# Two parts of the experts ahead of the late rows, and the last eight tiles routed as one group

### What is the reference?

```python
f = 1 / (1 + exp(-f_logit))                       # B, H, S, D = 4, 8, 768, 48
for t in range(S):                                # gated linear attention
    state = f[:, :, t, :, None] * state + einsum('bhd,bhe->bhde', k[:, :, t], v[:, :, t])
    y[:, :, t] = einsum('bhd,bhde->bhe', q[:, :, t], state)
x = y.transpose(0, 2, 1, 3).reshape(3072, 384)
noisy = x @ w_gate + log1p(exp(x @ w_noise)) * noise     # 8 experts
top2, top2_w = two best of noisy, softmax of the two
for e in range(8):                                # each token goes to two experts, F = 1024
    out[mask] += top2_w[mask] * (relu(x[mask] @ w1[e]) @ w2[e])
h = out @ w_in                                    # 384 x 2048
result = (h - tanh(h)) @ w_out                    # 2048 x 384
```

### What does the change do?

The tiles are routed in groups of 6, 6, 4 and 8, the last after attention. The parts are reordered: the first parts of experts 0 and 1, both of rows of the first 16 tiles alone, come first, then their second parts. Part 1's rows are loaded and transposed within part 0, and the two parts run as 16 steps on end; the branch and the load of the next rows come after them. Expert 1's weights are split in eight pieces by ScalarE and VectorE in the steps of part 0; GpSimd begins with expert 2. Expert 0's weights are split earlier, in tiles 16 to 22. The results of part 0 wait for the late scatters. The output tile `d_out` no longer shares room with the kept rows. The diff, without the rare branches:

```diff
-GROUPS = (6, 6, 4, 4, 4)
+GROUPS = (6, 6, 4, 8)
...
-FIRST_AT = {7: (0,), 13: (1,), 17: (2,), 21: (3,)}
-SECOND_AT = {8: (0,), 14: (1,), 18: (2,), 21: (3,)}
-RANKS_AT = {10: (0,), 16: (1,), 19: (2,), 22: (3,)}
-PLACES_AT = {10: (0,), 16: (1,), 20: (2,), 22: (3,)}
-ROWS_AT = {11: (0,), 16: (1,), 20: (2,), 22: (3,)}
+FIRST_AT = {7: (0,), 13: (1,), 17: (2,)}
+SECOND_AT = {8: (0,), 14: (1,), 18: (2,)}
+RANKS_AT = {10: (0,), 16: (1,), 19: (2,)}
+PLACES_AT = {10: (0,), 16: (1,), 20: (2,)}
+ROWS_AT = {11: (0,), 16: (1,), 20: (2,)}
 FLAG_AT = 22
-FIRST_W_HIGH = {20: 0, 21: 1}
-FIRST_W_LOW = {21: (0,), 22: (1,), 23: (2,)}
+FIRST_W_HIGH = {16: (0,), 18: (1,), 19: (2,), 20: (3,)}
+FIRST_W_LOW = {20: (0,), 21: (1, 2), 22: (3,)}
...
-PARTS = [(e, off, n) for e in range(E) for off, n in zip((0, PIECES[0]), PIECES)]
+ROOMS = list(zip((0, PIECES[0]), PIECES))
+PARTS = [(e, *room) for room in ROOMS for e in range(2)] + [(e, *room) for e in range(2, E) for room in ROOMS]
+EARLY_PARTS = 2
+EARLY_STEPS = EARLY_PARTS * FK
+SECOND_ROWS_AT = 2
...
+        rows_rest = sb("rows_rest", [P, NT * D - (2 * 2 * DK + 4) * TB])
         d_out = sb("d_out", [P, TILES, D])
...
             load_rows(0)
+            sp.wait_ge(kv_ps, keyed_before(NT))
+            load_rows(1)
...
-            load_rows(1)
...
-            pool.wait_ge(xg_in[0], 32)
             for j in range(2):
                 pool.wait_ge(first_split, 2 * j + 2)
                 load(1, j)
+            for i in range(EARLY_PARTS):
+                pool.wait_ge(xg_in[i], 32)
             scatter(LAST, LAST)
+            for j in range(2):
+                pool.wait_ge(second_split, 4 * j + 4)
+                load(2, j)
...
-            for j in range(2):
-                split(1, 1, j)
             for e in range(2, E + 1):
-                pool.wait_ge(m_y_ps, M_FIRST[2 * (e - 1)])
+                pool.wait_ge(m_y_ps, M_FIRST[parts_to(e - 2)])
...
-                if i in FIRST_W_HIGH:
-                    first_w_high(FIRST_W_HIGH[i])
+                for n in FIRST_W_HIGH.get(i, ()):
+                    first_w_high(n)
...
-            def first_w_high(j):
+            def first_w_high(n):
+                j, half = divmod(n, 2)
                 act.wait_ge(raw_in[j], 16)
-                nc.scalar.activation(slots[:, j * WCOLS:(j + 1) * WCOLS], raw_w[:, j, :], ACT.Copy
-                                     ).then_inc(first_hi, 1)
+                nc.scalar.activation(slots[:, n * WCOLS // 2:(n + 1) * WCOLS // 2],
+                                     raw_w[:, j, half * WCOLS // 2:(half + 1) * WCOLS // 2], ACT.Copy).then_inc(first_hi, 1)
+
+            def second_w_high(n):
+                j, quarter = divmod(n, 4)
+                act.wait_ge(raw_in[j], 32)
+                act.wait_ge(y_ps, NT)
+                at = SLOT + n * WCOLS // 4
+                nc.scalar.activation(slots[:, at:at + WCOLS // 4],
+                                     raw_w[:, j, quarter * WCOLS // 4:(quarter + 1) * WCOLS // 4], ACT.Copy
+                                     ).then_inc(second_hi, 1)
...
-            for c in range(FK):
-                m_h_high(c)
-                if c == 2:
-                    route_exp(LAST, LAST)
+            for s in range(EARLY_STEPS):
+                i, c = divmod(s, FK)
+                m_h_high(s)
+                if i == 0:
+                    second_w_high(c)
+                    if c == 2:
+                        route_exp(LAST, LAST)
+                    if 0 <= c - SECOND_ROWS_AT - 1 < M_TILES[1]:
+                        m_x_high(1, c - SECOND_ROWS_AT - 1)
+                elif c == 1:
+                    act.wait_ge(scattered_late, 2 * (NT - GROUP_AT[EARLY + 1]) * 16)
+                    m_results(0)
...
+                    elif off == 0 and e == 1:
+                        pe.wait_ge(second_split, 4)
...
-            for c in range(FK):
-                if c == RANKS_STEP:
+            for s in range(EARLY_STEPS - 1):
+                if s == RANKS_STEP:
                     ranks(LAST, LAST, pDX[0]).then_inc(rank_ps, 1)
-                if c + 2 < FK:
-                    m_up_chunk(c + 2)
-                m_down_chunk(c)
+                if 0 <= s - SECOND_ROWS_AT < M_TILES[1]:
+                    if s == SECOND_ROWS_AT:
+                        pe.wait_ge(route_step, steps_before(LAST) + 17)
+                    m_rows(1, s - SECOND_ROWS_AT)
+                if s + 2 < EARLY_STEPS:
+                    m_up_chunk(s + 2)
+                m_down_chunk(s)
...
-            for j in range(M_TILES[1]):
-                m_rows(1, j)
-            m_up_chunk(FK)
-            m_up_chunk(FK + 1)
-            for s in range(FK, M_STEPS):
+
+            for j in range(2):
+                m_rows(EARLY_PARTS, j)
+            m_down_chunk(EARLY_STEPS - 1)
+            for j in range(2, M_TILES[EARLY_PARTS]):
+                m_rows(EARLY_PARTS, j)
+            m_up_chunk(EARLY_STEPS)
+            m_up_chunk(EARLY_STEPS + 1)
+            for s in range(EARLY_STEPS, M_STEPS):
...
+            def second_w_low(n):
+
+                j, quarter = divmod(n, 4)
+                at = SLOT + n * WCOLS // 4
+                dve.wait_ge(second_hi, n + 1)
+                vec.tensor_tensor(slots[:, PART + at:PART + at + WCOLS // 4],
+                                  raw_w[:, j, quarter * WCOLS // 4:(quarter + 1) * WCOLS // 4],
+                                  slots[:, at:at + WCOLS // 4].bitcast(F32), ALU.subtract).then_inc(second_split, 1)
...
-            first_w_low(3)
             route_first(LAST, LAST)
             m_h_low(0)
+            second_w_low(0)
             route_second(LAST, LAST)
             m_h_low(1)
+            second_w_low(1)
             dve.wait_ge(rank_ps, 1)
             keep_ranks(LAST, LAST, pDX[0])
             route_places(LAST, LAST)
             m_h_low(2)
+            second_w_low(2)
             route_rows(LAST, LAST)
-            m_h_low(3)
...
+            for s in range(3, EARLY_STEPS):
+                i, c = divmod(s, FK)
+                m_h_low(s)
+                if i == 0:
+                    second_w_low(c)
+                    if 0 <= c - SECOND_ROWS_AT - 1 < M_TILES[1]:
+                        m_x_low(1, c - SECOND_ROWS_AT - 1)
+                elif c == 1:
+                    dve.wait_ge(scattered_late, 2 * (NT - GROUP_AT[EARLY + 1]) * 16)
+                    m_results(0)
```

More of the change, by code:

```diff
@@ L55 @@
 PACE = {(0, 0): 12, (0, 2): 13, (0, 4): 14, (1, 0): 17, (1, 2): 18, (1, 4): 19, (2, 0): 21, (2, 2): 22}
-assert GROUP_AT[-1] == NT and max(GROUPS) == CHUNKS
+GROUP = max(GROUPS)
+assert GROUP_AT[-1] == NT
 E, F = 8, 1024
@@ L73 @@
 assert WCOLS == FK * D and CLEARED % P == 0
-R_A, R_B, R_FLAG = D, D + E * CHUNKS, D + 2 * E * CHUNKS
+R_A, R_B, R_FLAG = D, D + E * GROUP, PAIRS * HPAD
 PART = 2 * WCOLS
@@ L110, with halves_to, parts_to @@
 M_FIRST = [sum(M_TILES[:i]) for i in range(len(PARTS) + 1)]
+def halves_to(i):
+    return sum(n % P > 0 for _, _, n in PARTS[:i + 1])
+def parts_to(e):
+    return 1 + max(i for i, part in enumerate(PARTS) if part[0] == e)
 def y_done(i, j):
@@ L160, in constants @@
     c[:, C_OFF:C_OFF + E] = E * CAP - CAP + (MORE * P - CAP) * np.arange(E)
-    c[:, C_EARLY] = PIECES[0]
+    c[:, C_EARLY:C_EARLY + EARLY_PARTS] = PIECES[0]
     for n in SIZES:
@@ L210, in build @@
         dx_lo = sb("dx_lo", [P, 2, DK, TB], F32R)
+        over_kept = ExitStack()
+        over_hi = sb("over_hi", [P, 2, P], F32R, stack=over_kept)
+        over_lo = sb("over_lo", [P, 2, P], F32R, stack=over_kept)
+        over_kept.close()
         th = sb("th", [P, 2, TB])
         g32 = sb("g32", [P, 2, TB])
+        rows_rest = sb("rows_rest", [P, NT * D - (2 * 2 * DK + 4) * TB])
         d_out = sb("d_out", [P, TILES, D])
-        assert (2 * 2 * DK + 4) * TB + TILES * D >= NT * D
         columns = d_out[:, :, :].rearrange("p j d -> p (j d)").rearrange("p (k c) -> p k c", c=TB)
@@ L251, in build @@
         yT = sb("yT", [P, PAIRS, P], stack=early)
-        r = {n: sb("r_" + n, [P, E, CHUNKS], stack=early) for n in
+        r = {n: sb("r_" + n, [P, E, GROUP], stack=early) for n in
              ("a", "e", "l", "nl", "t1", "t2", "a1", "ohs", "tot", "cum", "pos", "nl2", "m0")}
@@ L257, in build @@
         place = sb("place", [P, E, NT], stack=early)
-        v = {n: sb("v_" + n, [P, CHUNKS], stack=early) for n in
+        v = {n: sb("v_" + n, [P, GROUP], stack=early) for n in
              ("m1", "m2", "r1", "r2", "ex", "s", "w1", "pa", "pb")}
@@ L307, in build @@
         first_hi, first_split = sem("first_hi"), sem("first_split")
+        second_hi, second_split = sem("second_hi"), sem("second_split")
+        back_raw, back_hi, back_lo = sem("back_raw"), sem("back_hi"), sem("back_lo")
         route_step = sem("route_step")
@@ L432, in _ @@
                     sp.wait_ge(scattered_late, 2 * (NT - GROUP_AT[EARLY + 1]) * 16)
-                    sp.wait_ge(m_xT_ps, M_FIRST[1])
```

(97 more changed lines are left out.)

### What does the profiler show before the change?

One profiled execution on the slowest core, in us unless ns is written; L12 is line 12 of the kernel. 1 busy time (PEld: TensorE's weight loads), 2 busy tenths in 40 slices (PEclk: granted clock), 3 DMA queues, 4 the chain that ended last, 5 costly groups with the idle time before them and its releaser, 6 DMA issues.

```text
span 1031.1 us, 15278 instructions
## 1 busy us (share of the span) xinstructions
PE 998.7 (97%) x6390; PEld 890.4 (86%) x6390; DVE 440.0 (43%) x905; ACT 335.2 (33%) x618; POOL 277.1 (27%) x162
## 2 busy tenths in 40 slices
PE   4999989899999999999999999999999999999998
PEld 4887778799999999999999998888888888888887
DVE  6899985222323222221222236534434344344332
ACT  7766542221222222221222224433333333333322
POOL 1004755816070614325070722201102011010000
PEclk9999989999999999999999999999999999999999
DMA  9998535524142331404142232201101011010000
GB/s 350 398 420 322 206 124 208 167 96 148 51 135 87 111 112 56 158 32 150 50 156 67 85 127 77 62 1 62 31 31 46 16 51 43 3 59 1 31 1 31
DMA packets 33482, 112.48 MB, mean 109 GB/s; under 512 B 4352, under 2 KB 17792, under 8 KB 28672
## 3 DMA queue, kind: packets, MB, share of 16 engines
q0 software_dynamic: 10032, 60.56, 16.6%
q1 hardware_dynamic: 23376, 50.88, 13.9%
HBM read 76.82 MB, written 34.60 MB: 108 GB/s over the span
## 4 chain that ended last, share of the span: by engine, by line
PE 89%; DVE 6%; issue 2%; DMA 1%; ACT 1%; POOL 1%; SPq 0%; DVEq 0%; ACTq 0%
PE bank L1018 22%; PE bank L1043 19%; PE bank L1068 19%; PE bank L1080 19%; PE bank L1000 2%; DVE ft L1211 1%; PE bank L1039 1%; PE bank L1038 1%; PE bank L904 1%; DVE am L1255 1%; PE bank L958 1%; POOL expert_rows L497 1%; PE bank L913 1%; PE bank L1055 1%; PE bank L933 1%
## 5 line engine op out<-in xcount | busy, mean ns | idle before, releaser
L1443 DVE SCALAR_TENSOR_TENSOR g_lo<-bank,g_hi 128x384 fp32r<-128x384 f32 x128 | 71.4, 557 | 325.9 <-ACT g_hi L692 325.8
L1043 PE MATMUL bank<-slots,g_hi 128*128 128x384 f32 x768 | 196.4, 336 | 0.0
L1080 PE MATMUL bank<-g_hi,slots 128*128 128x512 f32 x576 | 192.8, 390 | 0.0
L692 ACT ACTIVATE g_hi<-bank 128x384 fp32r<-128x384 f32 (+1 forms) x128 | 66.3, 518 | 362.1 <-PE bank L1039 190.0
L1018 PE MATMUL bank<-dx_hi,slots 128*128 128x448 f32 (+1 forms) x768 | 173.2, 361 | 2.3 <-DVE dx_lo L1435 1.2
L1068 PE MATMUL bank<-dx_hi,slots 128*128 128x512 f32 x576 | 148.6, 393 | 0.6 <-DVE dx_lo L1624 0.6
L1018 PEld LDWEIGHTS bank<-dx_hi,slots 128*128 128x128 f32 x768 | 137.6, 191 | 8.9 <-DVE dx_lo L1435 1.4
L1043 PEld LDWEIGHTS bank<-slots,g_hi 128*128 128x128 f32 x768 | 139.5, 188 | 2.6 <-DVE d_out L1607 0.2
L1043 PE MATMUL bank<-slots,g_lo 128*128 128x384 f32 x384 | 129.0, 336 | 0.0
L1080 PEld LDWEIGHTS bank<-g_hi,slots 128*128 128x128 f32 x576 | 108.2, 188 | 22.3
L1068 PEld LDWEIGHTS bank<-dx_hi,slots 128*128 128x128 f32 x576 | 106.6, 188 | 22.0 <-issue 0.9
(11 more groups left out here) (140 smaller groups left out, 1104.9 us busy)
## 6 DMA issues: line engine op xcount, KB each, us to landing
raw_w<-w_all POOLq DMA_DIRECT2D x20, 1536.0 KB, 6.8
qk<-qk_t SPq DMA_DIRECT2D x11, 1024.0 KB, 9.7
expert_rows<-raw_w POOLq DMA_DIRECT2D x6, 1536.0 KB, 10.8
xg<-expert_rows SPq DMA_DIRECT2D x16, 576.0 KB, 4.2
expert_outs<-d_out SPq DMA_DIRECT2D x48, 192.0 KB, 2.0
vt<-v_pad SPq DMA_DIRECT2D x12, 512.0 KB, 11.7
ft<-f_t SPq DMA_DIRECT2D x11, 512.0 KB, 7.4
out<-d_out SPq DMA_DIRECT2D x18, 256.0 KB, 2.2
```

The costliest lines, as they stand in the source:

```text
L692: nc.scalar.activation(g_hi[:, s % 2, 0:n], pDH[s % 2][:, 0:n], ACT.Relu).then_inc(m_hhi, 1)
L1043: done = mm(pD[j][:, 0:D], g_part[:, s % 2, first:first + P], w_part, start=c == 0 and q == 0, stop=c == FK - 1 and q == 2)
L1080: done = mm(pD[j][:, :], slots[:, at:at + P], g_part[:, s % 2, :], start=c == 0 and n == 0, stop=c == FC - 1 and n == 2)
L1443: done = vec.scalar_tensor_tensor(g_lo[:, s % 2, 0:whole], pDH[s % 2][:, 0:whole], 0.0, g_hi[:, s % 2, 0:whole].bitcast(F32), ALU.max, ALU ...
```

### How fast was the old version?

| what | value |
|---|---|
| median of 3 runs | 1037.13 us (1032.28 to 1039.44) |
| the profiled execution | 1032.82 us, span 1031.1 us |
| busy: TensorE, VectorE, ScalarE, GpSimd | 97%, 43%, 33%, 27% |
| TensorE busy in 130 to 140 us, 150 to 160, 190 to 200 | 7.47, 7.03, 5.71 of 10 us |
| granted clock in 140 to 150, 190 to 200, and from 200 on | 0.66, 0.83, 1.00 |
| fourth group's routing on VectorE, in tiles 21 and 22 | 138.22 to 142.08 us and 146.27 to 149.79 us |
| step of part 0 on TensorE | up 1.83 us, down 1.92 us |

### What did the forecast say?

TensorE, busy 97%, was taken to bound the whole span. Terms of +3 (experts' start), +1 (late scatters) and -2 (boundary) made 2 us slower; the forecast was 1038.5 us, range 1030 to 1045.

### Did it help?

New time over old: 1.0064, so slower.

| | before | after |
|---|---|---|
| median | 1035.34 us, 6 runs | 1042.05 us, 6 runs (1039.97 to 1044.64) |
| ratio | 1 | 1.0064, 95% interval 1.0047 to 1.0081 |
| profiled execution's span | 1031.1 us | 1040.1 us |
| first up chunk of the experts begins | 157.72 us | 170.44 us |
| from there to the end | 873.4 us | 869.7 us |

The kernel is slower by 0.6%. The two traces lie 9 us apart and the medians 6.7, since the traced run of before was one of its fastest. The last two rows split the trace's difference: 12.7 us are lost before the first up chunk, 3.7 won after it. (An up chunk is one of the eight slices of a part's product with w1, a down chunk one of the product with w2; a part's step is one of each.)

What follows compares the result with a forecast made beforehand.

Steps and rivals of the forecast that it cites:

- late scatters: After part 0: its results wait for 16 scatters instead of 8, landed near 197 us; 1 us lost.
- the sum: Whole kernel: 3 us lost at the experts' start, 1 lost by late scatters, 2 gained at the boundary; 2 us slower.
- taking routing out of the last tiles: Before the experts: cannot start them earlier, since scatters and rows' load set the start; TensorE waits longer for the rows.
- the weights beside the rows' load: Start of expert work: the second expert's 3 MB go out beside the rows' load of 3.9 us; 2 us more.
- the strongest way to a slower kernel: Late scatters drawn out and weights loaded ahead of the rows each cost 6 us, 1050 us; chance of slower 0.07.
- the low-part piece ahead of the third group's places: Before the third group's scatters: a 1.75 us VectorE piece lengthens the chain by about 1.2 us.
- the boundary: After the first part, moved one part later: a down chunk hides two of three row tiles; 1 to 3 us gained.

### Why was the prediction right in its verdict and wrong in two of its terms?

The prediction was 1038.5 us with a range of 1030 to 1045, no change by more than 1%. The medians are 1035.34 before and 1042.05 after, ratio 1.0064: within the range, but three times the loss of 2 us that was summed. (The forecast stood 1.4 us above the 1037.13 of before then known, not the 2 of the sum.) In the traces the experts started 12.7 us later, where the sum had 3; that the total stayed within 1% is owed in part to a bound of 10 us being wide, and in part to a boundary that gave 3.7 us where 2 were forecast.

**Main cause.** The 3 MB of the second expert's weights were issued at 148.8 us instead of 161.4, 2 us ahead of the 0.69 MB of rows that the first expert part waits for. The rows' load took 10.89 us instead of 3.91. With the weights held until these rows had landed and all else of the change kept, it took 4.28 us and the kernel 1035.63 us, 6.4 less than with the change whole, against 1036.25 of before (ratio 1.000). With only half of these weights (1.5 MB) sent early in the otherwise unchanged kernel before, the load took 8.34 us and the kernel 1042.86 us (ratio 1.0056). With the weights early and the second part's rows held back instead, the load took 10.80 us and the kernel 1041.82.

**Right: taking routing out of the last tiles brings the experts no nearer.** The prediction said that scatters and rows' load set the start and that TensorE would only wait longer. It waited 3.9 us even with the weights held, and 10.6 with them early, against 1.1 before.

**Wrong, the size: the weights beside the rows' load, put at 2 us.** It was 7.0 us, and 6.6 when undone. The 2 us stood in the sum without a working; that these loads could cost 6 us was named only as the strongest way to a slower kernel. In the trace no packet of rows moved until 154 us, 3.1 us after the load's issue, and from 156 to 158 us the weights had 87.7% of the DMA engines and the rows 12.4%, with 61 packets each, of 12.3 KB against 1.5 KB. The Trainium skill, "DMA: Bandwidth & Descriptors", section "Queues, rings and completion order", says that each DMA engine goes round its queues and changes over only at the end of a packet. The trace agrees from 156 to 158 us, with 61 packets from either queue. Why no packet of rows moved in the first 3.1 us, where 32 had moved one microsecond after the issue in the kernel before, is not shown, and loads with packets of other sizes were not tried.

**Right in kind, small in size: the low-part piece ahead of the third group's places, put at 1.2 us.** The rows were known 2.6 us later (135.8 against 133.2). With this piece moved away from there and the weights held, the start came 2.2 us earlier and the kernel took 1034.13 us, 1.5 less than with the weights held alone. Starts of single traces varied by up to 1.3 us ahead of any edit, so the 1.5 us of the medians is the safer figure.

**Missing: the clock.** The prediction had no term for what a longer wait does to TensorE's speed. Before, the 5.9 us of work between the rows' landing and the first up chunk ran at a granted clock of 1.00 nearly to its end; after waits of 3.9 to 10.6 us it ran at half (1.2 GHz) and took 2.8 us more, the same in all six traces with such a wait. Holding the weights did not take this loss away, since 3.9 us of waiting remained. With the wait filled by products that nothing reads, the clock stayed at 1.00 and the stretch, counted from the first transposes, took 5.73 us, where it took 5.76 before and 8.52 with the wait left empty. The Trainium skill, "TensorE: Matmul & The Clock Gate", section "What's actually happening", says that the throttled state is the default and that activity releases it; the fall in the wait (0.70 in 152 to 154 us, then 0.50) and the 1.00 with the wait filled agree.

**Nearly right: late scatters, which the first part's results now wait for, put at 1 us.** In a trace whose first up chunk was itself 12.7 us late they landed at 208.8 us, within a step of when TensorE wanted the banks; its first down chunk behind them took about 0.2 us longer than the others (1.77 against 1.58 us).

**Right, a little small: the boundary, put at 2 us gained, 1 to 3.** From the first up chunk to the end, after took 3.7 us less (869.7 against 873.4). With the last down chunk put back ahead of the branch (and the weights held, the low-part piece moved) that stretch took 4.4 us more, about 3 of them at the boundary. The gain is not only the hidden row tiles. With the chunk between the waits the clock stayed at 1.00 and the 18 matmuls behind the boundary took 3.40 us; in the kernel before they took 4.68 at a clock of 0.69 (196 to 200 us).

The sum by what the traces measured: 6.98 us load, 2.76 clock and 2.98 for the rest of the chain (2.61 of it the later places, though the medians gave only 1.5 back for them) make the 12.72 us lost at the start; 3.7 gained after it leave the 9.0 us between the two traces, of which the medians show 6.7.

### What carries over to other kernels?

A large load that nobody is waiting for can delay a small one that the critical chain waits for several times over, here from 3.9 to 10.9 us: look at who is next in the chain when a load is moved forward, and hold the large one until the small one has landed. Whether it would do to issue it right behind the small one was not tried. Taking work off an engine ahead of a wait that is set elsewhere turns it into idle time, and idle time of TensorE can be paid twice: here the work behind waits of 3.9 us and more ran at half speed and took 2.8 us longer. At a place where TensorE has to wait several times in a row, keep back a piece of ready work to put between the waits; it was worth about 3 us here.

### What did the runs show of the hardware that was not expected?

- Two DMA queues, both with work, moved 61 packets each in 2 us, but 0.75 MB for one and 0.09 MB for the other, at 422 GB/s in all. The load with the small packets took 10.89 us, 2.8 times its time in the kernel before, and moved none in its first 3.1 us.
- The loss by TensorE's clock was a step, and not in proportion to the wait: 8.52 us for the same work after waits of 3.9, 4.3, 7.2, 10.5 and 10.6 us, 5.76 after 1.1.
- How long half speed lasts behind it differed from run to run: the first 27 up matmuls took 7.0 to 8.5 us for the same instructions, which alone moves a traced kernel by 1.5 us.
